# Group 0's scores before group 1's convolution, and the first expert's weight split in seven pieces

## What was changed

On every engine, group 0's steps are taken out of the loop over the groups. TensorE runs the 7 steps of group 0 without convolutions between them, then the convolution of group 1, and group 0's `positions` after its head 5. ScalarE and VectorE do group 0's copies, exponentials, marks and places in the same order, so group 0 is routed before the steps of group 1 and not within them. Groups 1 to 7 keep the loop. Besides, in group 6 the split of the first expert's weights, which was three operations on ScalarE in step 2 and three on VectorE in step 5, becomes seven pieces, one for each step: four of 128x512 (w1), two of 128x576 and one of 128x384 (w2).

```diff
--- before.py
+++ after.py
@@ -321,6 +321,7 @@
         e_pad = sem("early_padding_stored")
         w_raw = sem("weights_loaded")
         w_hi = sem("weights_high")
+        w_first = sem("first_weights_high")
         w_one = sem("first_weights_split")
         w_ready = sem("weights_split")
         WP = 3
@@ -335,6 +336,8 @@
         block = ctx.enter_context(nc.Block())
 
         BLOCK = 8
+
+        FIRST_PLACES = 5
 
         AHEAD_AT = 512 - SUB
         ALL = 256
@@ -448,6 +451,36 @@
             dve.wait_ge(w_hi, expert * WP + WP)
             dve.tensor_tensor(t2[:, :, 1, :], w2raw[:, :, :], t2[:, :, 0, :].bitcast(fp32),
                               ALU.subtract).then_inc(w_ready, 1)
+
+        PIECES = ((0, 0), (0, 1), (1, 0), (1, 1), (0, 3), (3, 6), (6, FC))
+        assert len(PIECES) == STEPS
+
+        def piece_of_weights(k):
+            a, b = PIECES[k]
+            if k < 4:
+                f = slice(b * (F // 2), (b + 1) * (F // 2))
+                return w1raw[:, a, f], w1s[:, 0, 0, a, f], w1s[:, 0, 1, a, f]
+            return w2raw[:, a:b, :], w2s[:, 0, a:b, 0, :], w2s[:, 0, a:b, 1, :]
+
+        def piece_high(act, k):
+            raw, high, _ = piece_of_weights(k)
+            ins = act.activation(high, raw, ACT.Copy)
+            if k < STEPS - 1:
+                ins.then_inc(w_first, 1)
+            else:
+                ins.then_inc(w_hi, WP)
+
+        def piece_low(dve, k):
+            raw, high, low = piece_of_weights(k)
+            if k < STEPS - 1:
+                dve.wait_ge(w_first, k + 1)
+            else:
+                dve.wait_ge(w_hi, WP)
+            ins = dve.tensor_tensor(low, raw, high.bitcast(fp32), ALU.subtract)
+            if k == 3:
+                ins.then_inc(w_one, 1)
+            if k == STEPS - 1:
+                ins.then_inc(w_ready, 1)
 
         def next_due(engine, l, k):
             return engine.value_load(tile_info[l][0:1, 1, bass.ds(k, 1)], min_val=0, max_val=E + SECOND * E)
@@ -1533,16 +1566,23 @@
                         .then_inc(c_embn, 1)
                     act.wait_ge(c_embn, 1)
                     act.activation(emb_stat[:, 1:2], emb_stat[:, 0:1], ACT.Sqrt).then_inc(c_embn, 1)
-            for g in range(NG):
+            for k in range(STEPS):
+                copy(0, k)
+            evacuate(1, 0)
+            exponentials(0)
+            for m in range(1, HH):
+                evacuate(1, m)
+            for g in range(1, NG):
                 for k in range(STEPS):
                     if g + 1 < NG and k % 2 == 1:
                         evacuate(g + 1, k // 2)
                     copy(g, k)
-                    if k == 2 and g > 0:
+                    if k == 2 and g > 1:
                         exponentials(g - 1)
-                    if g == WEIGHTS and k == 2:
-                        act.wait_ge(w_raw, 16 * NW)
-                        split_high(act, 0)
+                    if g == WEIGHTS:
+                        if k == 0:
+                            act.wait_ge(w_raw, 16 * NW)
+                        piece_high(act, k)
                 if g + 1 < NG:
                     evacuate(g + 1, STEPS // 2)
 
@@ -1678,25 +1718,31 @@
                 dve.reciprocal(xrow[r][:, :, C_GATE], rt_den[:, :]).then_inc(a_fin, 1)
                 assert put.count == PUT
 
-            for g in range(NG):
+            for k in range(STEPS):
+                copy(0, k)
+            route = Chain(dve, a_rt)
+            mark_scores(0, route)
+            mark_codes(0, route)
+            mark_buckets(0, route)
+            place(0)
+            for g in range(1, NG):
                 for k in range(STEPS + 1):
                     if k < STEPS:
                         copy(g, k)
-                    if k == 0 and g > 0:
+                    if k == 0 and g > 1:
                         route = Chain(dve, a_rt, (g - 1) * ROUTE)
                         mark_scores(g - 1, route)
-                    if k == 1 and g > 0:
+                    if k == 1 and g > 1:
                         mark_codes(g - 1, route)
-                    if k == 2 and g > 0:
+                    if k == 2 and g > 1:
                         mark_buckets(g - 1, route)
-                    if k == 4 and g > 0:
+                    if k == 4 and g > 1:
                         if g - 1 == NG - 1 - TAIL:
                             dve.wait_ge(a_pos, g)
                             ahead_dve(dve)
                         place(g - 1)
-                    if g == WEIGHTS and k == 5:
-                        split_low1(dve, 0, 0)
-                        split_low2(dve, 0, 0)
+                    if g == WEIGHTS and k >= 1:
+                        piece_low(dve, k - 1)
             route = Chain(dve, a_rt, (NG - 1) * ROUTE)
             mark_scores(NG - 1, route)
             x_low(dve, 0, 1)
@@ -1779,17 +1825,27 @@
             pe.wait_ge(c_emb, 1)
             pe.transpose(py[1][:, 0:E], emb_sq[:, 0:P], ident[0:E, 0:E])
             pe.transpose(py[1][0:DR, E:2 * E], emb_sq[:, P:D], ident[0:E, 0:E]).then_inc(c_embT, 1)
-            for g in range(NG):
+            for k in range(H):
+                if k < STEPS:
+                    transposes(0, k)
+                if k == 2:
+                    pe.wait_ge(c_rw, 7)
+                    pe.wait_ge(c_zero, ZEROS)
+                if k >= 2:
+                    scores(0, k - 2)
+            scores(0, STEPS - 1)
+            for h in range(H):
+                convolve(1, h)
+                if h == FIRST_PLACES:
+                    positions(0)
+            for g in range(1, NG):
                 for k in range(H):
                     if g + 1 < NG:
                         convolve(g + 1, k)
                     if k < STEPS:
                         transposes(g, k)
-                    if k == 4 and g > 0:
+                    if k == 4 and g > 1:
                         positions(g - 1)
-                    if g == 0 and k == 2:
-                        pe.wait_ge(c_rw, 7)
-                        pe.wait_ge(c_zero, ZEROS)
                     if k >= 2:
                         scores(g, k - 2)
                 scores(g, STEPS - 1)
```

## The computation

```python
def _attn_ref(x, weight):                      # x (4, 3584, 192), weight (8, 7)
    w = softmax(weight)                        # over the 7 taps of each head
    x_unf = x_pad[:, idx, :].reshape(B, S, K, H, group)
    return np.einsum('hk,bskhg->bshg', w, x_unf).reshape(B, S, D)

def _moe_ref(x, w_skip, w_gate, w1, w2):       # w1 (8, 192, 1024), w2 (8, 1024, 192)
    out = x.copy()
    do_compute = x @ w_skip > 0
    xc = x[do_compute]
    logits = xc @ w_gate
    e_idx = np.argmax(logits, axis=1)
    gate_w = softmax(logits)[np.arange(len(xc)), e_idx]
    for e in range(E):
        mask = e_idx == e
        h = np.maximum(xc[mask] @ w1[e], 0.0)
        y[mask] = gate_w[mask, None] * (h @ w2[e])
    out[do_compute] = xc + y
    return out
# _moe2_ref: the same with cosine logits against expert_emb, divided by tau, and no skip
```

## Where the time went without the edit

| | before |
|---|---|
| median of 3 runs | 1157.08 us |
| lowest, highest | 1155.46, 1160.78 us |
| the profiled execution | 1153.14 us, span 1151.6 us |
| busy, share of the span | TensorE 95%, VectorE 66%, ScalarE 49%, GpSimd 41% |

### Profiler output for the unedited kernel

How to read it: one execution, slowest core, us unless ns; L and a number is a source line. 1 busy time by engine, 2 the same in 40 slices (tenths; PEclk the granted TensorE clock), 3 DMA queues, 4 the chain that set the end, 5 groups by cost and what they waited for, 6 DMA issues and landing times.

```text
span 1151.6 us, 28235 instructions
## 1 busy us (share of the span) xinstructions
PE 1095.3 (95%) x8172; PEld 1052.9 (91%) x8173; DVE 764.4 (66%) x2242; ACT 559.4 (49%) x1524; POOL 467.4 (41%) x592
## 2 busy tenths in 40 slices
PE   5999969899999999999889999999999999999996
PEld 3878759799999999998889999999999999999996
DVE  6566768777777777777575656656566565565553
ACT  2444524334352534343355656656565565565553
POOL 1077777212121212121234544445445454454443
PEclk9999959999999999999899999999999999999998
DMA  5455355413313223133033131314113113111111
GB/s 168 137 179 169 109 169 174 128 36 93 100 31 100 68 64 96 30 105 92 24 100 114 53 106 47 113 49 112 49 42 113 49 43 113 49 47 49 49 49 39
DMA packets 63797, 99.43 MB, mean 86 GB/s; under 512 B 10147, under 2 KB 49786, under 8 KB 63632
## 3 DMA queue, kind: packets, MB, share of 16 engines
q1 hardware_dynamic: 42000, 48.28, 15.0%
q0 software_dynamic: 21760, 50.69, 14.8%
HBM read 64.47 MB, written 34.97 MB: 86 GB/s over the span
## 4 chain that ended last, share of the span: by engine, by line
PE 76%; DVE 12%; issue 6%; DMA 2%; DVEq 1%; POOL 1%; ACT 1%; SPq 1%; POOLq 0%
PE ph L1118 32%; PE py L1129 21%; PE py L1134 10%; PE ph L1726 2%; PE ph L1727 2%; DVE h_lo L875 1%; DVE xrow L1589 1%; PE pt L1107 1%; DVE w1s L443 1%; DVE y_sum L935 1%; DMA xg<-bucket_rows 1%; POOL bucket_rows L1495 1%; PE py L1757 1%; PE py L1756 1%; PE pu L1147 1%
## 5 line engine op out<-in xcount | busy, mean ns | idle before, releaser
L1129 PE MATMUL py<-w2s,h_hi 128*128 128x384 f32 x1472 | 440.8, 363 | 0.5 <-DVE h_lo L875 0.5
L1118 PE MATMUL ph<-xa_hi,w1s 128*128 128x256 f32 x1472 | 388.5, 285 | 6.5 <-issue 4.4
L631 ACT ACTIVATE h_hi<-ph 128x512 fp32r<-128x512 f32 x368 | 218.2, 593 | 313.1 <-PE ph L1118 311.7
L1134 PE MATMUL py<-w2s,h_lo 128*128 128x192 f32 x1472 | 346.2, 256 | 1.9 <-DVE h_lo L875 1.7
L875 DVE SCALAR_TENSOR_TENSOR h_lo<-ph,h_hi 128x512 fp32r<-128x512 f32 x368 | 249.2, 689 | 124.5 <-ACT h_hi L631 111.4
L1118 PE MATMUL ph<-xb,w1s 128*128 128x256 f32 x1472 | 294.9, 281 | 0.0
L1118 PEld LDWEIGHTS ph<-xa_hi,w1s 128*128 128x128 f32 x1472 | 279.7, 190 | 7.8 <-issue 5.7
L1134 PEld LDWEIGHTS py<-w2s,h_lo 128*128 128x128 f32 x1472 | 278.7, 191 | 2.3 <-issue 2.3
L1129 PEld LDWEIGHTS py<-w2s,h_hi 128*128 128x128 f32 x1472 | 270.8, 189 | 1.9 <-issue 1.0
L1118 PEld LDWEIGHTS ph<-xb,w1s 128*128 128x128 f32 x1472 | 227.4, 190 | 0.0
L1118 PE MATMUL ph<-xa_lo,w1s 128*128 128x256 f32 x736 | 207.2, 281 | 0.0
(11 more groups left out here) (264 smaller groups left out, 1539.0 us busy)
## 6 DMA issues: line engine op xcount, KB each, us to landing
xg<-bucket_rows POOLq DMA_DIRECT2D x89, 202.0 KB, 2.8
w2raw<-in_moe_w SPq DMA_DIRECT2D x16, 768.0 KB
w1raw<-in_moe_w SPq DMA_DIRECT2D x16, 512.0 KB
w1raw<-in_moe_w SPq DMA_DIRECT2D x32, 256.0 KB
work<-in_x SPq DMA_DIRECT2D x4, 1440.0 KB, 8.1
work<-in_x SPq DMA_DIRECT2D x4, 1344.0 KB, 8.1
bucket_rows<-fill SPq DMA_DIRECT2D x24, 202.0 KB, 3.4
xg_rest<-bucket_rows POOLq DMA_DIRECT2D x58, 64.0 KB, 2.7
```

Of the source, the lines that this page charges most:

```text
L631: act.activation(h_hi[:, 2 * q:2 * q + 2, :], ph[q][:, :].rearrange("p (c t) -> p c t", c=2), ACT.Relu).then_inc(layers[l]["h_high"], 1)
L1118: ins = pe.matmul(to, w, v[:, :], start=n == 0, stop=n == len(parts) - 1)
L1129: return pe.matmul(py[s][:, 0:2 * D], h_hi[:, f, t], w2s[:, slot, f, :, :].rearrange("p c d -> p (c d)"), start=f == 0, stop=f == FC - 1)
L1134: return pe.matmul(py[s][:, 0:D], h_lo[:, f, t], w2s[:, slot, f, 0, :], start=False, stop=False)
```

## Timing with the edit

About level: a run takes 0.41% more time than it did.

The changed kernel takes 1161.30 us (median of 20 executions, 1155.82 to 1169.08) and the kernel before 1157.09 us (20 executions, 1151.25 to 1162.98). The ratio is 1.0041, 95% interval 1.0026 to 1.0056: slower, by 4.2 us between the medians. (The ratios in this document are the recorded ones; they are not quotients of the two medians, which would be 1.0036 here.) The range of the prediction ended at 1160.5.

What follows compares the result with a forecast made beforehand. The prediction took GpSimd's row scatters to bound the first stage, where the change acts. Plus 2 us, minus 2 us and up to 1 us less TensorE waiting gave 1156.0 us, range 1152.0 to 1160.5.

Steps and rivals of the forecast that it cites:

- GpSimd's scatters set the end of the stage: First stage: 83 scatter intervals of 1.31 us set the first expert tile's load; group 0's 10 us are lost idle.
- The first scatter at about 45 us: Group 0 on GpSimd: its scores come about 6 us earlier, its first scatter at about 45 us instead of 55.
- the 10 us forecast: Group 0 on GpSimd: the first scatter's claimed move from 55 to about 45 us, then lost in an idle GpSimd.
- Group 0 alone leaves TensorE waiting: TensorE in group 0 waits for ScalarE's and VectorE's copies; group 1's convolution and all behind come about 3 us later.
- the sum: Whole kernel: plus 2, minus 2, and up to 1 us less TensorE waiting in group 6, giving 1156 us.
- The pieces give back 2 us of stalls: Group 6: split pieces remove 2 us of scatter stalls; up to 1 us less TensorE waiting reaches the end.
- The strongest way to the other side: TensorE idle 8 us instead of 3 in group 0, group 1's places 5 us later still, about 1162 us; no chance given.
- The other rival: TensorE keeps its clock and GpSimd's scatters run without stalls, 1151 us; no chance of its own given.

## Review

### Why the prediction was wrong

The main cause of the loss is TensorE's clock in group 0. With the convolution of group 1 taken out from between group 0's steps, TensorE waits twice (0.64 us for ScalarE's copy of the rows, 1.28 us for VectorE's copies of a step), its clock falls to 1.2 GHz and stays there from about 27 to 44 us. That costs 8.4 us; with the waits, group 2's convolution starts 10.2 us later and group 1's places come 9.6 us later. With seven useless matmuls put into these waits the clock stayed at full in this stretch, group 2's convolution started at 46.74 us instead of 51.21, the first expert tile was loaded at 170.05 us instead of 174.64, and the kernel took 1156.93 us, beside 1156.68 for the kernel before: a ratio of 1.0013 (0.9991 to 1.0034), where the changed kernel without them has 1.0041 (1.0026 to 1.0056). The intervals overlap; the cause is shown by the landmarks, and the times only agree with it. The order of group 0 brings the loss, not the weight pieces: with the new order and the undivided split the first tile was loaded at 175.32 us, with the pieces alone at 166.90 us (166.80 before).

- *GpSimd's scatters set the end of the stage, and an earlier first scatter is lost in a wait for group 1's places.* Right. GpSimd waited 11.80 us ahead of group 1's first scatter, and 11.79 us with the clock held. From group 1's first scatter to the 84th took 90.0 us, 90.5 before, so the first tile's load follows group 1's places and not group 0's.
- *The first scatter at about 45 us.* It came at 52.12 us, and at 47.66 us with the clock held and 4 us of filler in front. The half clock took 4.5 us or more of the 10 us forecast; it didn't matter for the end.
- *Group 0 alone leaves TensorE waiting, and all behind it comes about 3 us later.* This is the step that failed. The waits were even shorter than taken, 1.92 us; but the sum kept every matmul at its duration of before and had no term for the clock. It was 10.2 us: a transpose took 0.42 us instead of 0.27, a pair of convolution matmuls 1.33 instead of 0.73. The trace of the kernel before held a warning that went unread: in its group 7, which also has no convolution between its steps, the granted clock was 0.50 from 150 to 170 us, behind a wait of 4.0 us for VectorE's copies (timeline of TensorE and a window, kernel before):

```profile
148.37 0.37 PE L1755 MATMUL py<-rs_a,xT_hi 128*128 128x36 f32 x1 [4.01 <-DVE xT_b L1615]
...
150.00:155.00 5.00, 3.95 (x19) 3.29 (x18) 3.38 (x9) 2.42 (x9) 3.87 (x4) 0.50 1.05 314
```

- *The pieces give back 2 us of stalls, and up to 1 us more.* Wrong in size. With the pieces alone the stretch from the first to the 84th scatter shrank by 0.7 us, the first tile was loaded at 166.90 us (166.80 before), and the kernel took 1156.63 us beside 1156.68: no gain that can be measured. The stalls shrank, from 2.1 us in two scatters (1.51 and 2.50 us instead of 0.97) to 0.9 us in four (1.17 to 1.23 us), but did not go away. The Trainium skill says why the two engines meet at all ("GPSIMD Engine Reference", section "Specifications"): GpSimd shares its interfaces to SBUF with VectorE, and contends with operations that have two SBUF inputs. The subtraction of the split is one, and the trace agrees: a scatter took 2.50 us beside the undivided split, and 0.97 us where VectorE was not at it.
- *The strongest way to the other side: TensorE idle for 8 us instead of 3, 1162 us.* The time was close (1161.3), the mechanism was not, so the hit was luck: TensorE was idle for 1.9 us and slow for 17.
- *The other rival: TensorE keeps its clock and the scatters run without stalls, 1151 us.* Not reached. With the clock held in group 0 by useless matmuls, and the weights split in pieces, the first tile still came 3.3 us later than before; but those matmuls are up to 4 us of work themselves, so no run decides it.

The sum put right, by the profiled rows: the first tile's load 7.8 us later (group 1's places came 9.6 us later, but had lain ready for 2.2 us before, so its first scatter came 8.2 us later; 0.5 us came back between there and the 84th scatter, and 0.2 us was lost from its issue to the load), and 8.2 us at the end of the span. The medians differ by 4.2 us only. Part of that is that the traced execution of before was below its median, by 3.95 us. Another part seems to be that the clock doesn't fall in every execution. The changed kernel's four shortest took 1155.82 to 1157.34 us at a mean clock of 0.977 to 0.980, its seven longest 1163.53 to 1169.08 us at 0.968 to 0.972, and nine lie between; with the new order and the undivided split, four of ten took 1155.94 to 1157.33 us at a mean clock of 0.977 to 0.980, and six 1162.24 to 1165.80 us at 0.969 to 0.971. No execution of the shorter kind was traced, so this stays open.

Also open is what the new order costs at full clock. With the seven useless matmuls the first tile came 3.3 us later than before, and they are up to 4 us of work themselves; the two were not told apart. Nor is it known why, with useless matmuls, the traced executions lost some 5 us against the trace of before between 217 and 250 us, at a clock of 0.60 and 0.71 from 220 to 230 us with seven of them.

### What to carry to other kernels

Taking work away from between dependent steps of TensorE doesn't only expose the waits: where the engine was full and then waits again and again, price its matmuls at both clock levels, and look in the trace for a stage of the same kind that already runs so. A producer that starts earlier gains only until its second helping is due; follow the chain to the second group before counting the first. Useless matmuls in the gaps are a quick test of whether a loss is waiting or clock; they are a test and not yet a remedy, since they cost time of their own.

### What the runs showed of the hardware

- TensorE's clock fell behind idle pieces of 0.64 and 1.28 us, with only small transposes between them, while in the kernel before a single wait of 2.3 us, later on, left it at 1.00. The length of a single gap did not decide it. The wait and the clock around it, kernel before:

```profile
PE pu L1166 <- DVE run L907: 2.3, 1, 2.3
...
205.00:210.00 5.00, 2.74 (x22) 2.48 (x21) 4.62 (x21) 0.00 (x0) 0.59 (x1) 1.00 0.92 252
210.00:215.00 5.00, 4.60 (x41) 4.39 (x39) 4.62 (x19) 3.12 (x7) 2.56 (x3) 1.00 1.07 228
```

The Trainium skill describes the like of another kernel ("TensorE: Matmul & The Clock Gate", section "A second HAM failure mode: psum-queue depth-cycling"): short idle pieces between groups of matmuls, where TensorE cycles through PSUM banks, make the clock swing. Here the trace agrees only in part: TensorE alternated between two PSUM tiles with copies between, and the idle pieces were short, but the clock fell once and rose once.

- Once down, the clock stayed down though TensorE was hardly ever idle: from 27.14 us on there is no wait in the timeline, yet it rose only at about 43.9 us, 4 us into the convolution's large matmuls. At half clock the 128x128 transposes and 18- to 36-column score matmuls of group 0 filled the engine without bringing the clock back.
- Useless work of 4 us in the waits brought group 2's convolution forward by 4.5 us (46.74 us, 51.21 without it); the traced execution as a whole was no shorter for it (span 1159.5 us, 1159.8).
